# A mixture-of-experts pipeline on one core: the middle stage rebuilt as one program with the attention, and expert 0 started while P is normalised

## The edit

The middle becomes part of one program with the attention, so each engine goes from one to the other without a block boundary. The slots' first-layer weights are packed in pairs of experts: the rest of 64 rows of an even expert lies in partitions 0 to 63 of a fifth chunk, that of the odd one in 64 to 127, with a matching band of slot inputs, so a pair takes 5 chunks and not 6, and all eight experts' weights fit the space and are loaded during the attention. The second-layer slot weights 0 to 5 are asked for as the attention's tiles come free, 6 and 7 once x has been read. a of expert 0 is made in place, already in the row layout of a_buf[0], without the copy through DMA; a of the four pairs is made in blocks 0 to 3 of expert 0. All 64 steps of expert 0 are unrolled, and the Sinkhorn rounds run on VectorE between them, six steps to a round; the products of blocks 0 to 5 are stored in acc unscaled and multiplied by P on GpSimd later. The rest (experts 1 to 7) is as before.

```diff
+            e, k = i // NK, i % NK
+            k0, ks = KCH[k]
+            if e == NE // 2 and k == 0:
+                sp.wait_ge(sem("rows_split"), 6)
+                sp.wait_ge(sem("cols_turned"), 2)
+            dst = s_w1_t[e // 2][:, 2 * (e % 2) + k, :] if k < 2 else s_w1_t[e // 2][LOW * (e % 2):LOW * (e % 2) + ks, 4, :]
+            sp.dma_start(dst, s_w1[e, k0:k0 + ks, :]).then_inc(sem("s_w1_early"), 16)
...
+    def row_base(i):
+        return 5 + 6 * i
+    SUM_STEP = {row_base(i) + 3: i for i in range(SINKHORN)}
+    SUM_READ = {row_base(i) + 5: i for i in range(SINKHORN)}
+    RAW_BLOCKS = 6
+    assert row_base(SINKHORN - 1) + 5 < (RAW_BLOCKS + 1) * FJ + 2
+    def col_sums(i):
+        return bank[6 + (row_base(i) + 5) % 2][:, TB:TB + NE]
...
+    def a_bank(pair):
+        return bank[4 if pair == 0 else TPB * (1 - pair % 2) + 1]
...
+    def middle_sp(sp):
+        def second_layer(e):
+            sp.dma_start(s_w2_t[e][:, :, :], s_w2[e]).then_inc(sem(f"s_w2_in{e}"), 16)
+        def main_w1(pair):
+            name = sem(f"m_w1_in{pair}")
+            for par in range(2):
+                e = 2 * pair + par
+                sp.dma_start(m_w1_t[pair][:, 2 * par:2 * par + 2, :], m_w1[e, 0:2 * P, :].rearrange("(c p) f -> p c f", p=P)).then_inc(name, 16)
+                sp.dma_start(m_w1_t[pair][LOW * par:LOW * par + LOW, 4, :], m_w1[e, 2 * P:DM, :]).then_inc(name, 16)
+        sp.wait_ge(sem("sums_ready"), NG)
+        for e in range(3):
+            second_layer(e)
+        sp.wait_ge(sem("y_ready"), NG)
+        for e in range(3, 6):
+            second_layer(e)
+        sp.wait_ge(sem("slots_in_ready"), 1)
+        for e in range(6, NE):
+            second_layer(e)
+        sp.wait_ge(sem("first_done"), 1)
+        sp.dma_start(raw[0][:, :, :], m_w2[0]).then_inc(sem("raw_in0"), 16)
+        sp.wait_ge(sem("first_done"), 3)
+        main_w1(0)
+        for pair in range(1, NE // 2):
+            sp.wait_ge(sem("second_done"), 2 * pair)
+            main_w1(pair)
+        sp.dma_start(raw[1][:, :, :], m_w2[1]).then_inc(sem("raw_in1"), 16)
+        sp.wait_ge(sem("a_ready"), 1)
+        load_a(sp, 1, 0)
+    def middle_pool(pool):
+        pool.memset(stack[:, :, :], 0.0).then_inc(sem("stack_steps"), 1)
+        for i in range(4):
+            pool.wait_ge(sem("stack_steps"), i + 1)
+            pool.affine_select(out=stack[:, :, :], in_=stack[:, :, :], compare_op=ALU.not_equal, fill=1.0, base=-NSLOT * i,
+                               pattern=[[0, 4], [-1, NSLOT]], channel_multiplier=1).then_inc(sem("stack_steps"), 1)
+        pool.memset(si_band[:, :, :], 0.0).then_inc(sem("bands_zero"), 1)
+        pool.memset(si_band3[:, :], 0.0).then_inc(sem("bands_zero"), 1)
+        pool.wait_ge(sem("slots_in_ready"), 1)
+        pool.memset(h_band[:, :, :], 0.0).then_inc(sem("bands_zero"), 1)
+        pool.wait_ge(sem("c_shifted"), 1)
+        pool.memset(soT[:, :, :, :], 0.0).then_inc(sem("soT_zero"), 1)
+        pool.wait_ge(sem("raw_in0"), 16)
+        pool.wait_ge(sem("first_done"), 2)
+        pool.tensor_copy(w2_hi[0][:, :, :], raw[0][:, :, :]).then_inc(sem("w2_rounded"), 1)
+        pool.wait_ge(sem("w2_rounded"), 1)
+        pool.tensor_tensor(w2_lo[0][:, :, :], raw[0][:, :, :], w2_hi[0][:, :, :].bitcast(F32), ALU.subtract)\
+            .then_inc(sem("w2_split"), 1)
+        pool.wait_ge(sem("second_done"), NE)
+        pool.memset(acc[:, NG - TPB:NG, :], 0.0).then_inc(sem("acc_zero"), 1)
+        pool.wait_ge(sem("raw_in1"), 16)
+        pool.wait_ge(sem("a_done"), 1)
+        pool.tensor_copy(w2_hi[1][:, :, :], raw[1][:, :, :]).then_inc(sem("w2_rounded"), 1)
+        pool.wait_ge(sem("w2_rounded"), 2)
+        pool.tensor_tensor(w2_lo[1][:, :, :], raw[1][:, :, :], w2_hi[1][:, :, :].bitcast(F32), ALU.subtract)\
+            .then_inc(sem("w2_split"), 1)
+        pool.wait_ge(sem("cols_done"), SINKHORN)
+        for tb in range(RAW_BLOCKS):
+            pool.wait_ge(sem("acc_done"), TPB * (tb + 1))
+            tiles = slice(tb * TPB, (tb + 1) * TPB)
+            pool.tensor_tensor(acc[:, tiles, :], acc[:, tiles, :], prob[:, tiles, 0:1].to_broadcast([P, TPB, DM]), ALU.mult)\
+                .then_inc(sem("acc_scaled"), 1)
...
+        def round_first(half):
+            act.wait_ge(sem("a0_done"), half + 1)
+            act.activation(a_buf[0][:, HALF * half:HALF * (half + 1)], bank[3 + half][:, :], ACT.Copy).then_inc(sem("a0_rounded"), 1)
+        def round_a(pair):
+            act.wait_ge(sem("a_done"), pair + 1)
+            act.activation(a_hi[:, pair, :], a_bank(pair)[:, :], ACT.Copy).then_inc(sem("a_rounded"), 1)
+        act.wait_ge(sem("first_done"), NE // 2)
+        act.activation(h_rows[:, :], bank[4][:, 0:QUARTER], ACT.Relu).then_inc(sem("h_ready"), 1)
+        copy_c(0)
+        copy_c(1)
+        act.wait_ge(sem("second_done"), NE)
+        act.activation(so_rows[:, :], bank[0][:, 0:DM], ACT.Copy).then_inc(sem("so_ready"), 1)
+        copy_c(2)
+        copy_c(3)
+        round_first(0)
+        copy_c(4)
+        copy_c(5)
+        round_first(1)
+        for n in range(N_UP):
+            tb, j = n // FJ, n % FJ
+            round_hidden(act, n, j)
+            if n == 4:
+                act.wait_ge(sem("gneg_ready"), 1)
+                act.activation(prob[:, :, 0:NE], bank[5][:, 0:NG * NE].rearrange("p (g e) -> p g e", e=NE), ACT.Exp, bias=gneg[:, 0:1])\
+                   .then_inc(sem("prob_exp"), 1)
+            if j == 6 and tb < NE // 2:
+                round_a(tb)
...
+        for pair in range(NE // 2):
+            for c in range(5):
+                e = 2 * pair + c // 2
+                band = si_band[:, c % 2, BAND * e:BAND * e + NSLOT] if c < 4 else si_band3[:, BAND * pair:BAND * pair + NSLOT]
+                for i in range(4):
+                    last = pe.matmul(bank[4][NSLOT * i:NSLOT * (i + 1), 0:QUARTER], band,
+                                     s_w1_t[pair][:, c, i * QUARTER:(i + 1) * QUARTER],
+                                     start=pair == 0 and c == 0, stop=pair == NE // 2 - 1 and c == 4)
+            last.then_inc(sem("first_done"), 1)
+        pe.wait_ge(sem("c_split"), 2)
+        turn_c(0)
...
+        def first_a(half):
+            for c in range(NK):
+                last = pe.matmul(bank[3 + half][:, :], soT[:, c, :, :].rearrange("k r s -> k (r s)"),
+                                 m_w1_t[0][:, (0, 1, 4)[c], half * HALF:(half + 1) * HALF], start=c == 0, stop=c == NK - 1)
+            last.then_inc(sem("a0_done"), 1)
+        def pair_a(pair):
+            pe.wait_ge(sem(f"m_w1_in{pair}"), 64)
+            for c in range(NK):
+                for i in range(4):
+                    par, half = i // 2, i % 2
+                    last = pe.matmul(a_bank(pair)[NSLOT * i:NSLOT * (i + 1), :], soT[:, c if c < 2 else 2 + par, 0, :],
+                                     m_w1_t[pair][:, 2 * par + c if c < 2 else 4, half * HALF:(half + 1) * HALF],
+                                     start=c == 0, stop=c == NK - 1)
+            last.then_inc(sem("a_done"), 1)
+        pe.wait_ge(sem("soT_ready"), 1)
+        pe.wait_ge(sem("m_w1_in0"), 64)
+        first_a(0)
+        for k, (k0, ks) in enumerate(KCH):
+            last = pe.matmul(bank[5][:, NG * NE:NG * NE + NE], soT[0:ks, k, :, :].rearrange("k r s -> k (r s)"), wgs[0:ks, k, :],
+                             start=k == 0, stop=k == NK - 1)
+        last.then_inc(sem("sg_done"), 1)
+        turn_c(4)
+        turn_c(5)
+        first_a(1)
+        pe.wait_ge(sem("cT_ready"), NG // 4)
+        pe.wait_ge(sem("a0_ready"), 1)
+        up(pe, 0, 0, 0, 0)
+        up(pe, 0, 0, 0, 1)
+        pe.wait_ge(sem("sg_split"), 2)
+        for g in range(NG):
+            last = pe.matmul(bank[5][:, g * NE:(g + 1) * NE], cT[:, g * P:(g + 1) * P], sg[:, :], start=True, stop=True)
+        last.then_inc(sem("gate_logits"), 1)
+        pe.wait_ge(sem("a0_ready"), 2)
+        pe.wait_ge(sem("w2_split"), 1)
+        for n in range(N_UP):
+            tb, j = n // FJ, n % FJ
+            if n in SUM_STEP:
+                i = SUM_STEP[n]
+                pe.wait_ge(sem("lo_done"), n + 1)
+                pe.wait_ge(sem("cols_part"), i + 1)
+                pe.matmul(col_sums(i), ones[:, :], pcol_part[:, :], start=True, stop=True).then_inc(sem("cols_summed"), 1)
+            if n + 2 < N_UP:
+                up(pe, 0, 0, (n + 2) // FJ, (n + 2) % FJ)
+            else:
+                if n + 2 == N_UP:
+                    for half in range(2):
+                        pe.wait_ge(sem(f"a_buf_in1_{half}"), A_LOADS)
+                up(pe, 1, 1, 0, n + 2 - N_UP)
+            if j == 0 and 1 <= tb <= NE // 2:
+                pe.wait_ge(sem("a_ready"), tb)
+            if n == FJ:
+                pe.wait_ge(sem("prob_exp"), 1)
+            if j == 0 and tb >= 2:
+                pe.wait_ge(sem("acc_done"), TPB * (tb - 1))
+            down(pe, 0, 0, tb, tb % 2, j)
+            if n == 0:
```

(272 more changed lines are left out.)

1271 lines of the change are left out of this document (506 added, 765 removed).

## The computation

```python
def reference(...):
    x = attention(q, k, v, i_gate, f_gate, o_gate)   # xLSTM-like, B,H,S,D = 4,8,768,40 -> 3072 x 320
    x = soft_moe(x, phi, w1, w2)
    return sinkhorn_moe(x, w_gate, w1, w2)

def _moe_ref(x, phi, w1, w2):           # N=3072, D=320, 8 experts, 4 slots each, F=1024
    logits = x @ phi
    d = softmax(logits, axis=0)
    slot_input = (d.T @ x).reshape(E, S_per_e, D)
    for e in range(E):
        slot_out[e] = np.maximum(slot_input[e] @ w1[e], 0.0) @ w2[e]
    return softmax(logits, axis=1) @ slot_out

def _moe2_ref(x, w_gate, w1, w2):
    logits = x @ w_gate
    P = np.exp(logits - logits.max())
    for _ in range(8):
        P /= P.sum(1, keepdims=True) + 1e-09
        P /= P.sum(0, keepdims=True) + 1e-09
        P *= N / E
    for e in range(E):
        h = np.maximum(x @ w1[e], 0.0)
        out += P[:, e:e + 1] * (h @ w2[e])
```

## Where the time went without the edit

| what | value |
|---|---|
| median of 3 runs | 1020.42 us (1018.6 to 1036.8) |
| profiled execution, its span | 1020.29 us, 1018.6 us |
| TensorE busy; VectorE; ScalarE; GpSimd | 983.0 us (97%); 524.6; 315.5; 168.0 |
| last attention sums on TensorE (line 511) end | 162.2 us |
| first matmul of the middle (line 1033) starts | 169.78 us |
| granted clock, 215 to 225 us, 225 to 235, 245 to 255 | 0.51, 0.50, 1.00 |
| column sums of the Sinkhorn rounds (line 1160) | 16 matmul instructions, 3.9 us |
| second slot layer (line 1093) ends | 206.2 us |

### One profiled run, no edit

The page is one execution under the profiler, slowest core; times in us unless marked ns, Lnnn a source line. Parts: engine busy times, 40 slices in busy tenths (PEclk is TensorE's granted clock), DMA queues, the critical chain, the costliest instruction groups (busy, mean ns, idle before and its releaser), DMA issues.

```text
span 1018.6 us, 19281 instructions
## 1 busy us (share of the span) xinstructions
PE 983.0 (97%) x7229; PEld 912.0 (90%) x7229; DVE 524.6 (52%) x1113; ACT 315.5 (31%) x643; POOL 168.0 (16%) x154
## 2 busy tenths in 40 slices
PE   6999997978999999999999999999999999999998
PEld 3688884335899999999999999999999999999998
DVE  4877775235544445554444455444444554444454
ACT  2434321011333333333333333333333333333332
POOL 3387652032300110030003000300110030000000
PEclk7999997877999999999999999999999999999999
DMA  6587663897100200020002001000200020000111
GB/s 196 162 276 208 194 189 101 355 296 213 61 0 0 73 1 0 1 73 1 0 6 66 0 0 46 26 0 0 72 0 0 0 72 0 0 0 20 39 39 58
DMA packets 24042, 72.42 MB, mean 71 GB/s; under 512 B 3712, under 2 KB 7552, under 8 KB 21952
## 3 DMA queue, kind: packets, MB, share of 16 engines
q1 hardware_dynamic: 23712, 71.46, 22.5%
q10 hardware_dynamic: 288, 0.39, 0.1%
HBM read 63.72 MB, written 3.93 MB: 66 GB/s over the span
## 4 chain that ended last, share of the span: by engine, by line
PE 80%; DMA 2%; DVE 1%; issue 0%; ACT 0%; DVEq 0%; SPq 0%
PE bank L783 22%; PE bank L784 22%; PE bank L782 22%; PE bank L772 9%; DMA w_more<-in_m_w 2%; PE bank L1074 2%; PE bank L1120 1%; PE bank L1093 1%; PE bank L1041 1%; PE bank L1160 0%; DVE acc L890 0%; DVE pcol_part L1269 0%; PE bank L1058 0%; DVE prob L1280 0%; DVE psum_rows L1259 0%
## 5 line engine op out<-in xcount | busy, mean ns | idle before, releaser
L796 DVE SCALAR_TENSOR_TENSOR h_lo<-bank,h_hi 128x384 fp32r<-128x384 f32 x512 | 285.4, 558 | 383.2 <-ACT h_hi L791 383.2
L783 PE MATMUL bank<-w_lo,h_hi 128*128 128x320 f32 x1536 | 475.1, 309 | 0.0
L784 PE MATMUL bank<-w_hi,h_lo 128*128 128x320 f32 x1536 | 474.6, 309 | 0.0
L782 PE MATMUL bank<-w_hi,h_hi 128*128 128x320 f32 x1536 | 474.1, 309 | 0.0
L791 ACT ACTIVATE h_hi<-bank 128x384 fp32r<-128x384 f32 x512 | 251.3, 491 | 517.3 <-PE bank L772 517.3
L782 PEld LDWEIGHTS bank<-w_hi,h_hi 128*128 128x128 f32 x1536 | 289.4, 188 | 0.0
L784 PEld LDWEIGHTS bank<-w_hi,h_lo 128*128 128x128 f32 x1536 | 289.2, 188 | 0.0
L783 PEld LDWEIGHTS bank<-w_lo,h_hi 128*128 128x128 f32 x1536 | 288.2, 188 | 0.0
L772 PE MATMUL bank<-cT,a_buf 128*128 (+1 forms) x512 | 173.8, 340 | 0.4 <-DVE h_lo L796 0.4
L890 DVE SCALAR_TENSOR_TENSOR acc<-bank,prob,acc 128x320 f32 (+1 forms) x192 | 103.9, 542 | 3.0 <-PE bank L784 2.9
L868 POOL CAST w_hi<-raw 128x2560 fp32r<-128x2560 f32 x7 | 16.3, 2323 | 539.1 <-DMA raw<-in_m_w 451.1
(11 more groups left out here) (162 smaller groups left out, 463.5 us busy)
## 6 DMA issues: line engine op xcount, KB each, us to landing
s_w<-in_s_w SPq DMA_DIRECT2D x8, 1280.0 KB, 9.1
raw<-in_m_w SPq DMA_DIRECT2D x8, 1280.0 KB, 5.9
nat<-in_nat SPq DMA_DIRECT2D x24, 372.0 KB, 5.2
qk<-in_qk_t SPq DMA_DIRECT2D x48, 160.0 KB
w_ring<-in_s_w SPq DMA_DIRECT2D x14, 512.0 KB, 5.3
w_more<-in_m_w SPq DMA_DIRECT2D x5, 1024.0 KB, 19.9
out<-acc SPq DMA_DIRECT2D x8, 480.0 KB, 2.8
w_ring<-in_m_w SPq DMA_DIRECT2D x3, 1024.0 KB, 16.4
```

Of the source, the lines that this page charges most:

```text
L782: pe.matmul(dst, h_hi[j % HBUF][:, cols], w2_hi[par][:, j, :], start=j == 0, stop=False)
L783: pe.matmul(dst, h_hi[j % HBUF][:, cols], w2_lo[par][:, j, :], start=False, stop=False)
L784: last = pe.matmul(dst, h_lo[j % HBUF][:, cols], w2_hi[par][:, j, :], start=False, stop=j == FJ - 1)
L796: dve.scalar_tensor_tensor(h_lo[j % HBUF][:, :], bank[6 + j % 2][:, 0:TB], 0.0, h_hi[j % HBUF][:, :].bitcast(F32), ALU.max, ALU.subtract). ...
```

## A guess before measuring

Expert 0 of the last layer was taken as the bound: step 0's start 215.5 + 512 steps 764.7 + a 12 + sums and maximum 3.3 + tail 1.4 = 996.9 us span; with 1.7, 998.6. Forecast 999 us, range 993 to 1007.

## Measured

| | before | after |
|---|---|---|
| median | 1019.75 us (four runs) | 1003.5 us (1000.98 to 1004.16) |
| span of the profiled execution | 1018.6 us | 1002.1 us |
| TensorE busy, 215 to 262 us | 37.49 of 47 us | 47.00 of 47 us |
| granted clock, 215 to 262 us | 0.71 | 0.96 |

What follows compares the result with a forecast made beforehand.

Steps and rivals of the forecast that it cites:

- The main cause: Before step 0 and in steps 0 to 7: TensorE waits for first-layer weights (chain 23.31 us) and Sinkhorn rounds.
- The steps run free: Expert 0, last layer: VectorE, 4.61 of 10 us busy, has room for Sinkhorn and copies, perhaps a microsecond or two lost.
- The strongest way to the other side: Expert 0: VectorE's extra chains delay every h_lo, 64 steps take 2.0 us, not 1.49; adds 32 us, 1031 us; no separate chance.
- the tail: End of the kernel, behind the last step: 1.4 us, with step 8 put at 264.50 us and 504 steps after.
- The start of step 0: Start of expert 0, last layer: near 215.5 us, about 11.5 us after the second slot layer ends near 204.
- The second slot layer: Slots ahead of step 0: takes 7.79 us, ended at 206.2 us before, then ends near 204.
- the block change: Between attention and middle: 0.4 us of it goes.
- The clock at step 0: Start of expert 0, last layer: taken as full; the forecast sum has no term for a clock loss.
- What is put between the steps: Between expert 0's steps: a for four pairs, 12 us, plus eight column sums and the maximum, 3.3 us.
- The pairs of a: Between expert 0's steps: a for four pairs, 12 matmuls each, from 1.99 us for 8, together 12 us.
- packing: Slots' first layer: matmuls drop from 96 to 80, so about 2 of 15.64 us go.
- In-place a: Ahead of step 0: two halves of a for expert 0, estimated at 5.2 us.

Runs made afterwards that it cites:

- the old plan: Kernel after the change, with the earlier kernel's pieces of a for all four pairs and steps 0 to 6 between the eight rounds; 1015.93 us, ratio 0.9942.

## Review

### Why the prediction was right, and which terms were off

The measured time, 1003.5 us, lies in the forecast range (993 to 1007), 4.5 us above the likeliest value of 999 us.

**The main cause holds.** Ahead of the last layer's steady part TensorE waited for weights and for the rounds of P, and its clock was at half for much of that stretch (0.50 to 0.52 from 215 to 235 us): from 215 to 262 us it was busy for 37.49 us at a mean clock of 0.71. After the change it is busy for all 47 us at 0.96. Busy time multiplied by the mean clock gives an estimate of 26.6 us of full-clock work against 45.1, 18.5 us more in the stretch; the span fell by 16.5. The causes are two, and each is shown by undoing it. With the slots' second-layer weights asked for late again the kernel took 1016.34 us (ratio to the kernel before 0.993 and not 0.984): TensorE then waits 9.5 us for the weights of expert 0. With the rounds ahead of step 7 again, and only steps 0 to 6 and a of the pairs between them, it took 1015.93 us (ratio 0.9942). With both undone it took 1027.5 us (ratio 1.0048). So the two add, about 9 and 10 us, each known to about 4 us; in the second are up to 5.8 us in which multiplications of P stall beside GpSimd, which neither the kernel before nor, at a cost, the kernel after has. The forecast gave 0.60 to a gain of over 2%; the measured 1.6% lies below that line.

**The steps run free, as forecast.** The prediction said that VectorE has room for the rounds and the copies between steps. In the profile after, VectorE is busy 4.5 to 7.3 of 10 us there, TensorE shows no wait from 217 us on, and a step takes 1.493 us as before. The strongest way to the other side, steps of 2.0 us and 1031 us in all, did not happen. Near 1028 us (ratio 1.0035) comes the kernel with all rounds and all of a ahead of step 0: the loss is there when nothing stands between the rounds.

**The term that failed most: the tail.** The prediction took the step at 264.50 us of the kernel before for step 8 and was left with a tail of 1.4 us. It was step 10. The last `down` matmul starts at 1013.50 us, and three collections and the last store follow:

```profile
1013.50 0.31 PE L784 MATMUL bank<-w_hi,h_lo 128*128 128x320 f32 x1
1013.85 1.47 DVE L890 SCALAR_TENSOR_TENSOR acc<-bank,prob,acc 128x320 f32<-128x320 f32 x3 [2.88 <-PE bank L784]
1015.34 0.40 SPq L833 DMA_DIRECT2D out<-acc  x1
```

Counted back from there, 504 steps begin at 261.3 us, and the tail, from the end of TensorE's work, is 4.9 us, before and after. The wrong count closed for the kernel before, where two steps too many and a tail too short cancel. In the sum for the kernel after, which counts all 512 steps, they don't: 3.5 us too little. That is most of the 5.2 us by which the forecast span (996.9) missed the profiled one (1002.1).

**The start of step 0** was forecast at 215.5 us and came at 217.35. Its terms were off both ways, and that they nearly cancel is luck. The second slot layer was read as 7.79 us from a link of 112 instructions, and as ending at 206.2 us. It has 128, and in the kernel before it ends at 207.4:

```profile
198.40 9.12 PE L1093 MATMUL bank<-s_w,h_band 128*32 128x320 f32 x128
...
207.44 0.66 PE L1051 MATMUL bank<-ident,c_stack 128*128 128x128 f32 x4
```

In the kernel after it takes 8.8 us: 1.0 more than the term. From its end (204.67 us) to step 0 it is 12.7 us and not 11.5. The first slot layer took 10.46 us and not the forecast 13.6, as the clock was higher (0.84, 0.78 and 1.00 from 180 to 195 us, before 0.61, 0.71 and 1.00): 3.2 less. The middle began at 172.1 us in this execution, not near 169.4 (169.78 less 0.4 for the block change): 2.7 more. Its attention, whose code is the same, had a clock of 0.86 and 0.80 from 30 to 40 us, where it was 1.00 before. In six other runs with the same attention its last reduction starts between 168.5 and 171.4 us, here at 171.69. The block change itself was priced right: the first matmul of the middle follows that reduction by 0.05 us, and by 0.40 in the kernel before.

**The clock at step 0** was taken as full. It fell to half from 217.9 to 221.3 us, right behind 24 gate matmuls of 8 columns, through which TensorE was never idle: 1.7 us lost.

```profile
218.00:219.00 1.00, 1.00 (x6) 1.00 (x5) 0.56 (x1) 0.16 (x1) 0.00 (x0) 0.50 0.94 262
```

With the fifth chunk's product of each pair of experts added twice, in one execution, the same gate matmuls stand there and the clock stays at 1.00. So the loss does not come in every execution; what decides it is not known.

**What is put between the steps** was forecast at 15.3 us and takes 14.0. Eight column sums and the maximum take 2.3 of the forecast 3.3 us: a column sum costs about 0.22 us there (0.12 to 0.14 ahead of the next `up`, and 0.1 for the longer `up`). The pairs of a were right (11.6 us of 12).

**Packing and a in place.** The forecast 2 us for packing is near the 1.6 us that 16 more matmuls cost, in one execution of the kernel with 96 of them and one with 80. In-place a was forecast at 5.2 us of TensorE and took 5.4. With it replaced by the transfers the ratio was 0.9809 (0.9743 to 0.9874), which holds the 0.984 of the change as made, so no gain of it is seen.

The parts nearly add up: 3.5 (tail), 1.9 (start) and 1.7 (clock), less 1.3 (between the steps) and 0.4 (the steps' own: 764.3 us for 764.7), give 5.4 us, where the span was missed by 5.2.

### What to carry to other kernels

When a chain is bound twice, by a transfer and by a serial computation, price both, and undo them one at a time and together: here they were worth about 9 and 4 to 10 us and added, while the rest of a large rewrite showed no gain. Count steps from the last instruction back, not from a row in the middle, and read how many instructions a link of the chain holds, before a row's time is taken for the whole phase. Work put into an engine that has room still needs a look at which other engine runs at that moment.

### What the runs showed of the hardware

**VectorE's multiplication of P stalls beside GpSimd's reads.** It has two inputs in SBUF and takes 0.36 us. In the profile after:

```profile
238.81 2.32 POOL L862 CAST w_hi<-raw 128x2560 fp32r<-128x2560 f32 x1 [33.15 <-DMA raw<-in_m_w]
...
239.22 2.12 DVE L1177 TENSOR_TENSOR prob<-prob,psum_rows 128x192 f32<-128x192 f32 x1
```

It took 2.12 us here beside the cast, without a wait of TensorE behind it. In the three runs with the rounds ahead of the steps or the old plan between them it took 4.87, 4.93 and 4.91 us beside the split, with the fifth chunk twice 3.56, and 5.84 us in the run with a through DMA, where TensorE then waited 4.8. In each of these it ended about 0.2 us after the GpSimd instruction beside it did, as here (241.34 and 241.13 us). A reduction (0.50 us at 242.13 us, beside the split) and h_lo, which reads PSUM (0.54 to 0.56), kept their times. In the kernel before GpSimd only writes at that point, and the half-size multiplication keeps its 0.43 us for two:

```profile
235.30 6.50 POOL L989 MEMSET acc<- 128x7680 f32 x1 [17.97 <-PE bank L1120]
...
236.20 0.43 DVE L1280 TENSOR_TENSOR prob<-prob,psum_cols 128x96 f32<-128x96 f32 x2
```

The Trainium skill, SBUF — State Buffer, section "SBUF: two separate sides", says that a VectorE operation with two SBUF inputs and a GpSimd operation that reads SBUF take one port pair in turn, held for the whole instruction. The traces agree, with the numbers above. Moving GpSimd's split out of the rounds was not tried.

**A wait for weights costs twice.** In the run with the slots' second-layer weights asked for late the clock was 1.00 until 214 us and 0.50 from 215, where TensorE had done nothing since 210. The Trainium skill, TensorE: Matmul & The Clock Gate, section "HAM oscillation — how this bites in real kernels", describes such a fall in a wait for DMA; this trace agrees: the first six instructions of the in-place a after the wait took 5.34 us, where the same six took 2.84 us in the kernel after the change.
